# Softmax statistics of an attention and MoE kernel moved from SBUF to PSUM, with another prologue and pair order

### Which function is being tuned?

```python
def _attn_ref(q, k, v):
    ...
    def sm_attn(qq, kk, vv):
        s = scale * np.matmul(qq, kk.transpose(0, 1, 3, 2))
        s = s - np.max(s, axis=-1, keepdims=True)
        a = np.exp(s)
        a = a / (np.sum(a, axis=-1, keepdims=True) + 1e-09)
        return np.matmul(a, vv)
    q_d = q.reshape(B, H, Sd, factor, D).mean(axis=3)      # factor = 4, Sd = 144; k_d and v_d alike
    out_up = np.repeat(sm_attn(q_d, k_d, v_d), factor, axis=2)
    mask = np.abs(pos[:, None] - pos[None, :]) < factor
    scores = np.where(mask, scale * np.matmul(q, k.transpose(0, 1, 3, 2)), -1000000000.0)
    ...                                                    # the same softmax
    return out_up + np.matmul(attn, v)

def _moe_ref(x, w1, w2, w3, w_out):                        # 2304 tokens, 512 wide, inner 1024
    return ((x @ w1) * (x @ w2) @ w3) @ w_out

def _moe2_ref(x, w_gate, w1, w2):                          # 8 experts, one per token
    expert_idx = np.argmax(x @ w_gate, axis=1)
    ...
        h = np.maximum(xe @ w1[e], 0.0)
        out[mask] = gate_w[mask, None] * (h @ w2[e])
```

### Which lines change?

The maxima of both softmaxes, the sums of the local one and the inverses of both are small tiles; they move from SBUF to PSUM bank 7. The third group of transposes, which used bank 7, shares bank 3 with the first, and waits until the first group has been copied out. In a pair TensorE does the first group before the values of the means, ScalarE copies it ahead of taking the means' result and does the local exponentials earlier, and VectorE normalises the local probabilities ahead of the fold's subtraction and of `combine`. The band mask is made by VectorE from four iotas of GpSimd instead of twelve selects on GpSimd. In the prologue the first loads of the fold's weights come ahead of the first q and k, and the first half of the first fold ahead of the first scores. The loads of w2 are spread over two pairs.

```diff
@@ -146,6 +146,8 @@
     w3_r = [at(f"w3_r{b}", [P, HK, P], F32, W3_AT[b] + 2048) for b in range(4)]
     up = at("up", [P, SD], F32, TMP + 15264)
+    offset, below, above = (at(name, [P, KW], F32, TMP + 4864 + 160 * n) for n, name in enumerate(("offset", "below", "above")))
+
     a_sb = [at(f"a_sb{b}", [P, C], F32, TMP + 1536 * b) for b in range(2)]
     p_sb = [at(f"p_sb{b}", [P, C], F32, TMP + 3072 + 1536 * b) for b in range(2)]
     x2_sb = [at(f"x2_sb{m}", [P, D], F32, TMP + 6144 + 2048 * m) for m in range(M3)]
@@ -174,11 +176,8 @@
     rev = small("rev", [P, E_], F32)
     list_at = small("list_at", [P, E_], F32)
     token = small("token", [P, M3], F32)
-    nmax_l = small("nmax_l", [P, NW], F32)
-    max_d = small("max_d", [P, ND], F32)
     nmax_d = small("nmax_d", [P, ND], F32)
     sum_all = small("sum_all", [P, NW + ND], F32)
-    inv_all = small("inv_all", [P, NW + ND], F32)
     wg_d = small("wg_d", [P, KD, E_], F32)
     logits = small("logits", [P, M3, E_], F32)
     top = small("top", [P, M3], F32)
@@ -225,9 +224,11 @@
         ps = ctx.enter_context(nc.psum_tensor("ps", [P, 8, 512], F32))
-        GROUPS = ((3, range(0, 4), ()), (4, range(4, NH), range(0, ND)), (7, (), range(ND, 2 * ND)))
+        GROUPS = ((3, range(0, 4), ()), (4, range(4, NH), range(0, ND)), (3, (), range(ND, 2 * ND)))
         NG = len(GROUPS)
         FOLD_BANK = 1
+
+        nmax_l, sum_l, max_d, inv_all = (ps[:, 7, a:a + n] for a, n in ((0, NW), (16, NW), (32, ND), (48, NW + ND)))
         PLACES = [NH * (n % 2) + n // 2 for n in range(NW)]
@@ -244,7 +245,7 @@
         s_wohi, s_wolo = sem("s_wohi"), sem("s_wolo")
         s_w3hi, s_w3lo0, s_w3lo = sem("s_w3hi"), sem("s_w3lo0"), sem("s_w3lo")
         s_half = sem("s_half")
-        s_band, s_plzero = sem("s_band"), sem("s_plzero")
+        s_offset, s_band, s_plzero = sem("s_offset"), sem("s_band"), sem("s_plzero")
         s_w2raw = [sem(f"s_w2raw{k}") for k in range(KD)]
         s_w2hi, s_w2lo = sem("s_w2hi"), sem("s_w2lo")
         s_foldhi, s_foldfree = sem("s_foldhi"), sem("s_foldfree")
@@ -371,16 +372,16 @@
                 settled(sp)
                 load_v4(i, b)
-            load_qk(0, 0)
             load_half(0, 0, 0)
             for i in range(HK):
                 load_wo(i)
+            load_qk(0, 0)
             load_half(0, 1, 1)
...
             load_half(1, 0, 2)
+            load_half(1, 1, 3)
             load_qk(1, 1)
-            load_half(1, 1, 3)
             load_v4(0, 0)
             load_vw(0, 0)
             next_qk(2, 0)
@@ -388,11 +389,11 @@
             load_half(2, 0, 0)
             load_v4(1, 1)
             load_vw(1, 1)
-            load_w1(0, 0)
-            load_w1(0, 1)
             next_qk(3, 1)
             sp.wait_ge(s_half, 2)
             load_half(2, 1, 1)
+            load_w1(0, 0)
+            load_w1(0, 1)
             with sp.Fori(1, KD) as j:
                 for b in range(2):
                     i = 2 * j + b
@@ -408,9 +409,9 @@
                 if i + 4 < NHALF:
                     next_half(i, i % 2, i // 2 + 2)
                 next_v(i, i % 2)
-                if i == PAIRS - 3:
+                if i in (PAIRS - 3, PAIRS - 2):
                     sp.wait_ge(s_half, NHALF)
-                    for k in range(KD):
+                    for k in range(KD // 2 * (i - PAIRS + 3), KD // 2 * (i - PAIRS + 4)):
                         sp.dma_start(w_r[:, W2 + F * k:W2 + F * (k + 1)], w2[P * k:P * (k + 1), :]
                                      ).then_inc(s_w2raw[k], 16)
             sp.wait_ge(s_pvl, PAIRS)
@@ -497,7 +498,13 @@
             for b in range(2):
                 chain.link(nc.gpsimd.memset(qkm[b][:], 0.0))
-            chain.link(nc.gpsimd.memset(band[:], 0.0))
+            for quarter in range(4):
+                chain.link(nc.gpsimd.iota(offset[quarter * LW:(quarter + 1) * LW], [[1, KW]], base=0,
+                                          channel_multiplier=-1, allow_small_or_imprecise_dtypes=True))
+            nc.gpsimd.sem_inc(s_offset, 1)
+            chain.link(nc.gpsimd.memset(ident[:], 0.0))
+            select(ident[:], ALU.not_equal, 1.0, 0, [[-1, P]], 1)
+            nc.gpsimd.sem_inc(s_const, 1)
             def means_qk(i, b, n):
                 po.wait_ge(s_qk[b], n * 16 + 16)
@@ -527,36 +534,16 @@
                 nc.gpsimd.tensor_tensor(w_s[:, LO, cols], w_r[:, cols], w_s[:, HI, cols].bitcast(F32), ALU.subtract
                                         ).then_inc(s_wlo, 1)
-            def make_band():
-                for quarter in range(4):
-                    t = band[quarter * LW:(quarter + 1) * LW, 0:1]
-                    select(t, ALU.is_ge, NEG, 0, [[0, 1], [1, KW]], -1)
-                    select(t, ALU.is_ge, NEG, 2 * PAD, [[0, 1], [-1, KW]], 1)
-                one = band[:, 0:1].to_broadcast([P, NW - 1, KW])
-                chain.link(nc.gpsimd.tensor_tensor(band[:, 1:NW], band[:, 1:NW], one, ALU.add))
-                last = PLACES.index(NW - 1)
-                for quarter in range(4):
-                    t = band[quarter * LW:(quarter + 1) * LW]
-                    if quarter % 2 == 0:
-                        select(t[:, 0:1], ALU.is_ge, NEG, -PAD, [[0, 1], [1, KW]], 0)
-                    else:
-                        select(t[:, last:last + 1], ALU.is_ge, NEG, KW - 1 - PAD, [[0, 1], [-1, KW]], 0)
-                nc.gpsimd.sem_inc(s_band, 1)
-
             nc.gpsimd.sem_inc(s_sd, 2)
...
             means_qk(0, 0, 0)
-            make_band()
-            chain.link(nc.gpsimd.memset(ident[:], 0.0))
-            select(ident[:], ALU.not_equal, 1.0, 0, [[-1, P]], 1)
-            nc.gpsimd.sem_inc(s_const, 1)
             w3_lo(2, 2)
+            w3_lo(3, 3)
             means_qk(1, 1, 0)
-            w3_lo(3, 3)
+            means_qk(2, 0, 1)
             w3_lo(4, 0)
-            means_qk(2, 0, 1)
             chain.leave(1)
             with po.Fori(0, NP1 // 2) as j:
                 chain.enter(j, 4)
@@ -733,6 +720,9 @@
                         pe.wait_ge(s_ptfree, NG * i + NG)
                     if g == 1:
                         pe.wait_ge(s_dnorm, i + 1)
+                    if g == 2:
+                        pe.wait_ge(s_ptfree, NG * i + NG + 1)
+                        settled(pe)
                     for n, t in enumerate(tiles):
                         half, tile = t // ND, t % ND
                         tr = nc.tensor.transpose(ps[0:HD, bank, P * n:P * (n + 1)],
@@ -787,19 +777,21 @@
                     settled(pe)
                     half_fold(n + 2, b, b, FOLD_BANK)
                 values_local(i, b, n)
+                if ahead:
+                    transposes(i + 1, 1 - b, (0,))
                 values_means(i, b)
                 if ahead:
-                    transposes(i + 1, 1 - b, (0, 1, 2))
-
-            scores(0, 0, 0)
+                    transposes(i + 1, 1 - b, (1, 2))
+
             pe.wait_ge(s_w3lo0, 1)
             half_fold(0, 0, 0, 5, first=True)
+            scores(0, 0, 0)
             pe.wait_ge(s_w3lo0, 2)
             half_fold(0, 1, 1, 5, first=True)
+            pe.wait_ge(s_w3lo, 1)
+            half_fold(1, 0, 2, 6)
             pe.wait_ge(s_const, 1)
             transposes(0, 0, (0, 1, 2))
-            pe.wait_ge(s_w3lo, 1)
-            half_fold(1, 0, 2, 6)
             scores(1, 1, 0)
             pe.wait_ge(s_w3lo, 2)
             half_fold(1, 1, 3, 6)
@@ -1092,36 +1084,37 @@
             def pair(i, b, n, ahead=2, w3=True, piece=False, fold=True):
                 if ahead == 2:
                     exp_means(i + 2, b)
+                    exp_local(i + 2, b)
                 if w3:
...
                     fold_hi(n + 2, FOLD_BANK)
-                take_means(i)
-                if ahead == 2:
-                    exp_local(i + 2, b)
                 if piece:
                     piece_hi(i, b, n)
                 if ahead:
-                    copy_transposes(i + 1, (0, 1, 2))
+                    copy_transposes(i + 1, (0,))
+                take_means(i)
+                if ahead:
+                    copy_transposes(i + 1, (1, 2))
             w3_hi(0, 0)
...
             wo_hi(HK)
+            wo_hi(HK + 1)
             exp_means(0, 0)
-            wo_hi(HK + 1)
-            exp_local(0, 0)
             wo_hi(HK + 2)
             wo_hi(HK + 3)
+            exp_local(0, 0)
             w3_hi(2, 0)
+            w3_hi(3, 0)
             fold_hi(0, 5)
             copy_transposes(0, (0, 1, 2))
-            w3_hi(3, 0)
-            w3_hi(0, 1)
             exp_means(1, 1)
             exp_local(1, 1)
+            w3_hi(0, 1)
             fold_hi(1, 6)
             with act.Fori(0, NP1 // 2) as j:
                 for b in range(2):
@@ -1312,27 +1305,29 @@
                 stt(probs, ps[:, 0, 0:NW * KW].rearrange("p (w k) -> p w k", k=KW),
                     SCALE, band[:], ALU.mult, ALU.add).then_inc(s_masked, 1)
                 dve.wait_ge(s_masked, i + 2)
```

(41 more changed lines are left out.)

### Where does the old version spend its time?

One profiled execution on the slowest core, in us unless ns is written; L12 is line 12 of the kernel. 1 busy time (PEld: TensorE's weight loads), 2 busy tenths in 40 slices (PEclk: granted clock), 3 DMA queues, 4 the chain that ended last, 5 costly groups with the idle time before them and its releaser, 6 DMA issues.

```text
span 736.5 us, 16224 instructions
## 1 busy us (share of the span) xinstructions
PE 691.3 (94%) x6093; PEld 622.0 (84%) x6094; DVE 438.0 (59%) x945; ACT 265.1 (36%) x600; POOL 177.0 (24%) x191
## 2 busy tenths in 40 slices
PE   5899889889999999999999999798999999999993
PEld 3577777779989999899899898688889989989892
DVE  5689999982216727637457388451656657356350
ACT  5344444461212212221213114232536556355330
POOL 5557776640000010010100102222311321311101
PEclk9899999868999999999999999999999999999998
DMA  9778766832010020020010340207365576475300
GB/s 274 171 192 227 206 184 173 238 100 98 0 44 1 1 43 0 0 43 0 17 26 0 88 184 1 73 0 267 114 244 191 160 252 228 122 252 181 128 15 23
DMA packets 44953, 84.00 MB, mean 114 GB/s; under 512 B 10830, under 2 KB 19024, under 8 KB 44784
## 3 DMA queue, kind: packets, MB, share of 16 engines
q1 hardware_dynamic: 40416, 72.26, 32.5%
q0 software_dynamic: 4496, 11.18, 4.7%
HBM read 73.83 MB, written 11.18 MB: 115 GB/s over the span
## 4 chain that ended last, share of the span: by engine, by line
PE 74%; DVE 12%; issue 5%; DMA 3%; POOL 2%; ACT 2%; DVEq 0%; ACTq 0%; POOLq 0%
PE ps L826 27%; PE ps L899 16%; PE ps L907 14%; PE ps L833 11%; DVE inv_all L1335 2%; DVE w_s L1282 2%; PE ps L699 1%; PE ps L891 1%; DVE x_t L1362 1%; DMA expert_lists<-entry,slot 1%; DVE max_d L1321 1%; PE ps L759 1%; DMA xg<-x_rows,entry_g 1%; DVE pl L1339 1%; DVE pl L1317 1%
## 5 line engine op out<-in xcount | busy, mean ns | idle before, releaser
L826 PE MATMUL ps<-x_s,w_s 128*128 128x384 f32 x1152 | 202.8, 336 | 0.8 <-DVEq L1492 0.8
L826 PEld LDWEIGHTS ps<-x_s,w_s 128*128 128x128 f32 x1152 | 201.9, 189 | 1.6 <-issue 1.2
L899 PE MATMUL ps<-x_s,w_s 128*128 128x256 f32 (+3 forms) x864 | 120.9, 300 | 2.0 <-DVE w_s L1282 1.1
L899 PEld LDWEIGHTS ps<-x_s,w_s 128*128 128x128 f32 x864 | 119.2, 190 | 3.5 <-issue 1.5
L907 PE MATMUL ps<-w_s,h_s 128*128 128x512 f32 x504 | 116.8, 391 | 0.0
L907 PEld LDWEIGHTS ps<-w_s,h_s 128*128 128x128 f32 x504 | 93.9, 188 | 19.1
L833 PE MATMUL ps<-w3o_s,h_s 128*128 128x512 f32 x432 | 101.5, 393 | 0.0
L1414 DVE TENSOR_TENSOR p_sb<-a_sb,ps 128x384 f32<-128x384 f32 x48 | 26.6, 555 | 118.3 <-ACT a_sb L1143 116.0
L833 PEld LDWEIGHTS ps<-w3o_s,h_s 128*128 128x128 f32 x432 | 80.9, 189 | 16.4
L1421 DVE CUSTOM_DVE_ANT_0 junk<-x_sb,wg 128x512 f32<-128x512 f32 x128 | 88.2, 689 | 4.1 <-DVE logits L1421 1.3
L608 POOL DMA_INDIRECT expert_lists<-entry,slot x18 | 20.6, 1144 | 290.9 <-DVE slot L1457 287.3
(11 more groups left out here) (138 smaller groups left out, 730.0 us busy)
## 6 DMA issues: line engine op xcount, KB each, us to landing
e_raw<-in_ew SPq DMA_DIRECT2D x16, 2048.0 KB, 8.2
qk_b<-in_qk SPq DMA_DIRECT2D x16, 582.0 KB, 4.1
v_b<-in_v SPq DMA_DIRECT2D x16, 288.0 KB
x_rows<-x_sb SPq DMA_DIRECT2D x18, 256.0 KB, 4.2
w_r<-in_w3t SPq DMA_DIRECT2D x16, 256.0 KB, 4.1
vw_b<-in_vwin SPq DMA_DIRECT2D x16, 240.0 KB, 3.5
vw_b<-in_vwin SPq DMA_DIRECT2D x16, 192.0 KB, 4.0
w_r<-in_wo SPq DMA_DIRECT2D x8, 256.0 KB, 6.4
```

The costliest lines, as they stand in the source:

```text
L826: mm = nc.tensor.matmul(ps[:, 2 * (f % 2) + w, 0:C], w_s[:, s, col:col + P], x_s[:, r, k, :], start=(k == 0 and n == 0), stop=(k == KD - 1 ...
L899: mm = nc.tensor.matmul(ps[:, f % 2, 0:width], w_s[:, s, k * FF + f * P:k * FF + (f + 1) * P], x_s[:, r, k, c0:c0 + width], start=(k == 0 ...
```

### How long did it take before?

| | us |
|---|---|
| median of 3 runs | 740.63 |
| the profiled execution | 738.22 |
| its span | 736.5 |
| TensorE matmul busy (PE) | 691.3 |
| VectorE busy (DVE) | 438.0 |
| ScalarE busy (ACT) | 265.1 |
| GpSimd busy (POOL) | 177.0 |

### What happened to the run time?

Faster: a run takes 1.7% less time than it did.

The kernel after takes 727.69 us (median of 4, 726.56 to 728.08) against 740.18 us (median of 4) before: ratio 0.9832, 95% interval 0.9818 to 0.9846, or 12.5 us less. The profiled executions took 738.22 and 728.08 us.

The account below looks back on a forecast made before the run. VectorE, held by GpSimd, was taken to bound the attention stage, with TensorE the limit once freed. Gains of 4 (prologue), 9 and 1 (loop) and 3 us (last pairs) sum to 17, less 3 gives 14: 726.5 us, range 720 to 733.

Parts of the forecast that it names:

- new waits on ScalarE's copies and a lower clock: Whole kernel: 3 us taken off the 17 us sum of gains, leaving 14 us.
- The prologue (4 us): Before the pair loop: band from VectorE, first folds ahead and weights loaded earlier give about 4 us.
- The loop (10 us): Attention pairs: PSUM operands free VectorE; eight pairs up to 117 us give 9 us, the next four 1 us.
- about 7.8 us per pair: Attention pairs, 120 to 140 us: TensorE's need, from 19.15 of 20 us busy at 8.1 us a pair.
- TensorE needs scores and copies earlier than now, which the new order supplies.: Attention pairs, with TensorE as the limit: the new order gives it scores and copies early enough; no size given.
- The forecast's price for the shared bank in its slower case: Attention pairs: last transposes wait 0.3 us in each of 16 pairs; part of the 745 us case; slower by over 0.2%: 0.04.
- The rival that the PSUM operands free nothing: Attention: VectorE's instructions stay held; part of the strongest slower case, 745 us; slower by over 0.2% given 0.04.
- the late first scores: Prologue: delayed scores leave TensorE idle at the start; part of the slower case of 745 us, no size of its own.
- The last pairs (3 us): Four last attention pairs: VectorE waits of about 2 us before the local values; 3 us counted as gain.
- The later stages keep their time: Stages behind the attention: bound by TensorE, so their time does not change.

### Why was the prediction right in its total and partly wrong in its terms?

**What the time came from.** The kernel fell from 740.18 to 727.69 us. The main cause is in the attention loop: VectorE's softmax instructions with two inputs in SBUF, or from SBUF to SBUF, were held by GpSimd's (they took longer beside them than alone), and VectorE, busy 19.4 of 20 us, set the pace. With the statistics in PSUM the two multiplies fell from 1.72 and 1.80 us to 0.60 and 0.51 us, and TensorE became the limit: ten pairs take 80.57 us in place of 86.64. With the whole change except PSUM they take 83.63. Making GpSimd's means narrower in the old kernel, with no other edit, took the same ten pairs to 79.22 us, which shows that it was GpSimd's work that cost them. PSUM alone was not enough: it needs an order in which TensorE does not wait for the bank that two groups of transposes then share (below).

The Trainium skill, page "SBUF — State Buffer", section "Who interferes with whom", states that a VectorE instruction with two SBUF inputs contends with a GpSimd one that reads SBUF, and that the later one is blocked until the first ends. The trace agrees: the means' multiply took 1.72 us when it started 0.01 us behind a 1.28 us subtraction, and 0.61 us with GpSimd idle; the local multiply, 0.52 us with GpSimd idle, took 0.51 us with a PSUM input inside a subtraction of 1.27 us.

**The range and the sum.** Forecast were 726.5 us and 720 to 733 us; measured 727.69. The sum was 4 us for the prologue, 10 for the loop, 3 for the last pairs, less 3 for new waits on ScalarE's copies and a lower clock. By the starts of the means' scores the traces have 5.3 us by the fifth pair, 6.1 over the ten pairs from there and 2.1 behind them. The loop's term was too large and the prologue's too small, and that they offset each other is luck; so is that the 3 us taken off come near, as the new waits they stood for do not show in the loop (TensorE has no gap there), while the later stages took 3.3 us more in the profiled executions, with a longer stretch at the lower clock.

**The prologue (4 us).** The mechanism was right as a whole: the other prologue alone (band from VectorE, earlier loads and folds) brought the fifth pair 4.0 us forward, to 47.68 us; that kernel took 732.7 us. Which of its parts does it was not tried. The other 1.3 us come with either of two things: with PSUM statistics in the old order the fifth pair starts at 46.41 us, and with SBUF statistics in the new order at 45.85 us, against 46.38 with both. That VectorE is held in the prologue too was left out of the term: a small multiply at 11.24 us took 0.78 us, and 0.17 us from 60 to 120 us.

**The loop (10 us).** The forecast was that eight pairs of 9.05 us, up to 117 us, gain 1.15 us each and four more 1 us together. The pace was right (9.04 us by VectorE's maxima from 57.06 to 111.30 us), and so was that TensorE would become the limit. Mis-sized was TensorE's own need: "about 7.8 us per pair" was read from busy time in a window; after, it is busy without a gap and a pair takes 8.06 us (7.92 in the old kernel with narrower means). By the starts of the scores five pairs had the full pace (9.06 us from 68.20 to 113.51 us) and gained 5.0 us together, the two before them 0.4 and the three behind them 0.7.

**"TensorE needs scores and copies earlier than now, which the new order supplies."** This sentence of the prediction is true, but it passes over a step that is as large as the main term. The third transposes must leave bank 7 and wait in bank 3 for ScalarE's copy of the first group. With statistics in PSUM and the shared bank but the old order, the kernel took 737.93 us (ratio 0.9973, interval up to 1.0), and ten pairs 88.96 us: ScalarE copied the first group only behind the means' values, and TensorE waited up to 0.9 us in a pair for that copy. With the new prologue as well it took 734.28 us; there the wait is 0.9 us in each pair up to 101 us and 0.3 us in the four behind them. Moving the first transposes ahead of the means' values, and ScalarE's take of those behind the copy (and so behind the local exponentials), gave 726.76 us and 80.62 us for the ten pairs, as the whole change does. The forecast's price for the shared bank in its slower case, 0.3 us a pair, was thus a third of the wait in most pairs of the old order.
**The rival that the PSUM operands free nothing** fell by the durations of the instructions, and the late first scores (11.73 us in place of 6.60) did not delay the fifth pair. But part of the loop's gain does not need PSUM: with everything of the change except PSUM the kernel took 730.1 us (ratio 0.9872, 0.9832 to 0.9913), 83.63 us for the ten pairs. The new order meets GpSimd's instructions at other places and loses less to them: the two multiplies and the two small adds take 4.09 us a pair by their means, against 4.74 before. Which move of the order does that was not tried.

**The last pairs (3 us).** They gave 2.1 us, from the start of the fifteenth pair's scores. Spreading the w2 loads was hardly needed for it: with all w2 loads at once, and of the order in a pair only the first transposes and the take moved, this part took 25.48 us against 24.93, and the stage ended at 152.0 us against 151.88. The size fits only by this marker; counted from VectorE's maxima this part grew by 1.9 us.

**The later stages keep their time.** Their code is the same. In the two profiled executions they took 571.1 and 574.4 us; in five other runs with whole computation 572 to 574 us. The difference lies where TensorE waits for the first expert's rows, and it is not tied to the change by any run: that part took 571.1 to 572.2 us before, with PSUM alone and with everything but PSUM, and 572.9 to 574.4 us in the other four.

### What carries over to other kernels?

When two engines each show busy time, compare one instruction's duration beside the other engine's work and away from it; the surplus is a wait that the busy share hides, and an operand in another memory can remove it. Before paying for that with a PSUM bank, look at who last used the bank: a shared bank turns a copy on ScalarE into a wait of TensorE unless the copy is issued ahead of everything that waits for later matmuls. Test such parts together and apart, since here PSUM alone gave nothing in the loop, the order alone 3 us, and both 6 us.

### What did the runs show of the hardware that was not expected?

- A held VectorE instruction does not start from nothing when GpSimd's ends: the multiply that takes 0.61 us free ended 0.45 us after the GpSimd subtraction (113.92 + 1.72 against 113.91 + 1.28 us), as if about 0.16 us of it were done by then (an estimate from these four numbers).
- A small instruction can be held for long too: an add over 128x3 elements took 1.18 us on the mean with the new order and SBUF statistics, and 0.16 us with its input in PSUM. Which instruction pays depends on the order: with the new order it was this add, and the means' multiply was free at 0.61 us.
- After TensorE's wait for the first expert's rows its clock is granted at the lower level for unequal times. First the kernel before, then the kernel after, windows as above (the granted clock is the third number from the end):

```profile
465.00:470.00 5.00, 1.08 (x5) 0.55 (x3) 0.81 (x5) 0.31 (x1) 2.55 (x3) 1.00 0.58 164
470.00:475.00 5.00, 4.60 (x22) 3.83 (x22) 1.38 (x2) 1.67 (x3) 0.00 (x0) 0.66 0.15 48
475.00:480.00 5.00, 5.00 (x45) 5.00 (x45) 2.09 (x5) 2.46 (x6) 0.00 (x0) 1.00 0.16 57
```

```profile
455.00:460.00 5.00, 3.25 (x11) 2.63 (x12) 1.05 (x2) 1.17 (x2) 0.34 (x1) 0.60 0.30 93
460.00:465.00 5.00, 5.00 (x22) 4.65 (x21) 0.50 (x2) 0.59 (x1) 0.00 (x0) 0.50 0.15 56
465.00:470.00 5.00, 5.00 (x40) 5.00 (x40) 2.56 (x7) 2.38 (x5) 0.00 (x0) 0.88 0.00 2
```

0.50 is 1.2 GHz and 1.00 is 2.4 GHz. The wait ahead was alike (4.10 and 4.18 us for the gathered rows), yet the low stretch is several us longer after (windows of 0.60, 0.50 and 0.88 against one of 0.66), and twelve matmuls at 462.9 us took 2.91 us in place of 1.67. That is about the 3.3 us by which the two executions differ behind the attention. The long stretch is also in the traces with the prologue alone, with PSUM and the prologue in the old order, and with the first group early; the short one in those with PSUM alone and with everything but PSUM. What decides the length was not tried.
